# Rank products behind 17 steps of a weight product, and one-hot products without steps between them

## What was changed

The rank products are placed after 17 steps instead of 24. Then 13 steps follow instead of 14. The 36 one-hot products follow each other with no step between them (before, one step stood behind every second of them), and the remaining 34 steps come after the last. ScalarE rounds the first unit's w1 after row block 4 of w3 x w_out instead of 5. The residual of the last quarter of that w1 is subtracted by VectorE, with the other three quarters, and no longer by GpSimd before the gather.

```diff
-    MID = 4 * FC + 6
+    RANK = 2 * FC + 1
+    MID = 3 * FC + 6
...
-        pool.wait_ge(keep.w1_hi_done, DC)
-        nc.gpsimd.tensor_tensor(keep.w1_lo[:, DC - 1, :], keep.w1_raw[:, DC - 1, :], as_f32(keep.w1_hi[:, DC - 1, :]),
-                                ALU.subtract).then_inc(keep.w1_lo_done, 1)
         pool.wait_ge(slots_known, 1)
...
-        for x in steps[:3 * FC]:
+        for x in steps[:RANK]:
             product(*x)
...
-        for x in steps[3 * FC:MID]:
+        for x in steps[RANK:MID]:
             product(*x)
         for n in range(INV):
             inverse(n)
-            if n % 2:
-                product(*steps[MID + n // 2])
-        for x in steps[MID + INV // 2:]:
+        for x in steps[MID:]:
             product(*x)
...
-            if i == FC - 3:
+            if i == FC - 4:
                 act.wait_ge(keep.w1_loaded, 16)
...
-        sp.wait_ge(w1_lo_first, DC - 1)
+        sp.wait_ge(w1_lo_first, DC)
...
-        begin_at(pool, w1_lo_done, DC - 1)
+        begin_at(pool, w1_lo_done, DC)
...
-                            if c < DC - 1:
-                                pe.wait_ge(w1_lo_first, c + 1)
+                            pe.wait_ge(w1_lo_first, c + 1)
...
-        for c in range(DC - 1):
+        for c in range(DC):
             dve.wait_ge(w1_hi_done, c + 1)
```

## The computation

```python
def reference(q, k, v, tau, moe, moe2):
    x = attention(q, k, v, tau)                     # (2304, 512)
    noisy = x @ w_gate + log1p(exp(x @ w_noise)) * noise
    top2 = argpartition(-noisy, 2, axis=1)[:, :2]   # two of 8 experts
    top2_w = softmax_of(noisy at top2)
    for e in range(8):
        for k in range(2):
            mask = top2[:, k] == e
            out[mask] += top2_w[mask, k, None] * (relu(x[mask] @ w1[e]) @ w2[e])
    h = (out @ m_w1) * (out @ m_w2) @ m_w3          # gated block, d_ff 1024
    return h @ m_w_out                              # (2304, 512)
```

## Baseline

| What | Value |
|---|---|
| Profiled execution's own time | 1201.82 us |
| Span of its profile | 1200.1 us |
| TensorE matmul busy | 1157.8 us (96%) |
| VectorE, ScalarE, GpSimd busy | 469.0, 494.6, 470.9 us |
| Mean granted TensorE clock | 0.987 |
| First step of w3 x w_out starts | 349.4 us |
| One-hot flags of both experts written | 359.5 us |
| Rank products start | 366.1 us |
| VectorE starts to read the finished table of slots | 398.7 us |
| Last step of w3 x w_out ends | about 404.7 us |
| Last gathered block of the first unit lands | 410.5 us |

### Profiler output for the unedited kernel

The page is one execution under the profiler, slowest core; times in us unless marked ns, Lnnn a source line. Parts: engine busy times, 40 slices in busy tenths (PEclk is TensorE's granted clock), DMA queues, the critical chain, the costliest instruction groups (busy, mean ns, idle before and its releaser), DMA issues.

```text
span 1200.1 us, 20382 instructions
## 1 busy us (share of the span) xinstructions
PE 1157.8 (96%) x6896; PEld 992.3 (83%) x6896; DVE 469.0 (39%) x1010; ACT 494.6 (41%) x947; POOL 470.9 (39%) x544
## 2 busy tenths in 40 slices
PE   5999999999899899999999999999959999999998
PEld 4677676776687798989899898989859999899997
DVE  6777777877477521212121221212123122231211
ACT  4676776776461343334333433333342122231221
POOL 4767667664230444646454555545441000000000
PEclk9999999999899899999999999999979999999999
DMA  5333433421323643332424242324230201102000
GB/s 174 111 123 107 141 114 129 133 95 59 119 87 128 232 149 115 119 125 101 146 89 139 87 139 96 130 100 126 105 113 1 80 18 61 55 23 79 9 18 27
DMA packets 57234, 120.11 MB, mean 100 GB/s; under 512 B 10032, under 2 KB 18224, under 8 KB 57200
## 3 DMA queue, kind: packets, MB, share of 16 engines
q1 hardware_dynamic: 50400, 97.64, 23.8%
q0 software_dynamic: 6800, 22.03, 5.6%
HBM read 97.89 MB, written 21.76 MB: 100 GB/s over the span
## 4 chain that ended last, share of the span: by engine, by line
PE 69%; DVE 2%; DMA 1%; issue 0%; POOL 0%; ACT 0%; SPq 0%; POOLq 0%; DVEq 0%
PE ps L1179 18%; PE ps L1191 18%; PE ps L1227 17%; PE ps L1241 8%; PE ps L757 2%; PE ps L1159 2%; PE ps L737 2%; PE ps L765 1%; PE ps L1202 1%; PE ps L729 1%; DMA e_x_rows<-x_scratch,e_rows 0%; DMA k_w_raw<-y_scratch 0%; POOL e_x_rows L719 0%; DMA y_scratch<-e_y_sb,e_dest 0%; DVE k_raw L827 0%
## 5 line engine op out<-in xcount | busy, mean ns | idle before, releaser
L1112 POOL TENSOR_TENSOR e_w_lo<-k_w_raw,e_w_hi 128x512 fp32r<-128x512 f32 (+1 forms) x96 | 158.0, 1663 | 58.6 <-ACT e_w_hi L1254 57.7
L1179 PE MATMUL ps<-e_xT_hi,e_w_hi 128*128 128x312 f32 x512 | 157.5, 308 | 0.0
L1179 PE MATMUL ps<-e_xT_lo,e_w_hi 128*128 128x312 f32 x512 | 157.0, 307 | 0.0
L1179 PE MATMUL ps<-e_xT_hi,e_w_lo 128*128 128x312 f32 x512 | 156.8, 306 | 0.0
L1362 DVE SCALAR_TENSOR_TENSOR e_hT_lo<-ps,e_hT_hi 128x312 fp32r<-128x312 f32 x128 | 61.8, 483 | 195.4 <-ACT e_hT_hi L1272 195.4
L504 DVE TENSOR_REDUCE neg_max<-ps 128x1 f32<-128x576 f32 x144 | 108.9, 756 | 63.3 <-PE ps L330 59.0
L1227 PE MATMUL ps<-e_xT_hi,e_w_hi 128*128 128x384 f32 x384 | 129.4, 337 | 1.6 <-DVE e_xT_lo L1380 1.6
L1227 PE MATMUL ps<-e_xT_hi,e_w_lo 128*128 128x384 f32 x384 | 129.2, 337 | 0.0
L1227 PE MATMUL ps<-e_xT_lo,e_w_hi 128*128 128x384 f32 x384 | 129.2, 337 | 0.0
L1191 PE MATMUL ps<-e_w_hi,e_hT_hi 128*128 128x512 f32 (+1 forms) x320 | 128.4, 401 | 0.0
L1191 PE MATMUL ps<-e_w_hi,e_hT_lo 128*128 128x512 f32 (+1 forms) x320 | 125.3, 392 | 0.0
(11 more groups left out here) (207 smaller groups left out, 2319.1 us busy)
## 6 DMA issues: line engine op xcount, KB each, us to landing
k_w_raw<-in_moe_w SPq DMA_DIRECT2D x18, 2048.0 KB, 8.2
a_q_raw<-in_q SPq DMA_DIRECT2D x15, 640.0 KB, 4.5
a_k_raw<-in_k SPq DMA_DIRECT2D x15, 576.0 KB, 5.3
k_w_raw<-y_scratch SPq DMA_DIRECT2D x10, 768.0 KB, 5.3
v_sb<-in_v SPq DMA_DIRECT2D x16, 352.0 KB, 2.9
k_raw<-x_scratch SPq DMA_DIRECT2D x18, 256.0 KB, 2.8
out<-e_x_rows SPq DMA_DIRECT2D x18, 256.0 KB, 2.0
x_scratch<-e_x_rows SPq DMA_DIRECT2D x16, 256.0 KB, 2.4
```

Source lines behind the costliest of these rows:

```text
L1112: nc.gpsimd.tensor_tensor(lo[:, c, :], raw[:, c, :], as_f32(hi[:, c, :]), ALU.subtract).then_inc(lo_sem, 1)
L1179: last = nc.tensor.matmul(ps[:, 2 * (f % 2) + half, 0:HALF], w[:, c, f * P:(f + 1) * P], x[:, c, cols], start=(c == 0 and r == 0), stop=(c ...
```

## A guess before measuring

TensorE's 34 steps behind the one-hots, then the transposes, were to bound the start of the units: up-projection 3.6 us later, about 1.1 us back at even chances, sum +3.0 us, so 1204.6 us, range 1203.2 to 1206.8.

## Timing with the edit

The edit hardly moved the run time (+0.4%).

The changed kernel takes 1205.86 us (median of 8 runs, 1204.65 to 1207.12), the kernel before 1201.59 us (median of 8) in the same comparison. The ratio is 1.004 with a 95% interval of 1.0031 to 1.0048: slower by 4.3 us. The profiled execution took 1205.29 us and its span is 1203.5 us.

What follows compares the result with a forecast made beforehand.

Steps and rivals of the forecast that it cites:

- The gain that went nowhere: Routing stage: table of slots ready near 388.5, 10 us earlier, gather landing near 400; TensorE does not gain from it.
- The earlier rank: Before the one-hots: rank products behind 17 steps run 4.8 us earlier, first one-hot written at 372.2 instead of 377.0.
- The steps were to end at 411.7 us: Behind the one-hots: 34 steps of 0.69 us take 23.3 us, to 411.7; before, the steps ended at 404.7.
- From there to the up-projection it gave 4.5 us: Transposes after the steps: first residual ends after 2.0 us, two more rounds bring 2.5; up-projection near 416.1, 3.6 later.
- even chances that the granted clock would hold: First up-projections, at clock 0.50 before: about 1.1 us comes back if the clock holds, with even chances.
- The clock in the one-hot stretch: Half-idle one-hot stretch on TensorE: a clock that falls there would add 2 us, outside the sum.
- The GpSimd subtraction: Old one-hot stretch of 21.7 us: about 2 us were a VectorE operation delayed beside GpSimd's residual subtraction.

## Afterwards

### Why the forecast of a slower kernel was right

**The main cause.** The change took 18 steps of w3 x w_out (about 0.68 us each, 12 us of TensorE) out of the stretch of the 36 one-hot products and put them behind it, between the finished table of slots and the first unit. The stretch itself became only 5.2 us shorter (from 21.2 to 16.0 us), because VectorE writes a pair of one-hot matrices each 0.44 us, and 36 pairs take it nearly 16 us even with no steps between. With one step put back behind every second one-hot, and all else as in the change, the kernel took 1199.1 us instead of 1205.9: 6.7 us less, against 12 - 5.2 by this account. That kernel was 2.9 us faster than the kernel before, so the other parts of the change help, and the moved steps cost more than the whole loss of 4.3 us.

**The gain that went nowhere.** The prediction said that the table of slots would be ready 10 us earlier and that this would not help. So it was: the table was read at 388.25 instead of 398.73 us. Before, TensorE had only 9 steps left at that point (6.0 us) and then waited 3.4 us for gathered rows. After, it had 34 left (23.8 us), so the gather was out of the chain, and the transposes of the gathered rows started 7.3 us later. With 16 of these 34 steps left out (that kernel lacks part of the sum w3 x w_out), it took 1197.0 us, 8.9 less: they stood on the path that sets the end.

**The earlier rank.** Placing the rank products behind 17 steps instead of 24 brought the first one-hot product 5.3 us forward, 4.7 of it counted from each trace's first step, as the prediction worked out. Without steps between the one-hots this moved work from before them to behind them. With the rank products back behind 24 steps the changed kernel took 1205.6 us, so that part was worth nothing measurable. With the earlier rank kept and the steps put back between the one-hots, TensorE no longer waited for the gather (3.4 us before), and the kernel beat the kernel before by 0.2% (interval 0.1 to 0.3%). How much of that is the earlier rank's was not tried alone.

**The terms that were mis-sized.** The prediction gave 3.0 us (1204.6 us, range 1203.2 to 1206.8), and 4.3 were measured, inside its range. The steps were to end at 411.7 us and ended near 412.1; the prediction's own terms give 412.0, since 34 steps of 0.69 us are 23.5 us and not 23.3. From there to the up-projection it gave 4.5 us; the trace has 5.6. The first round of transpose, copy and residual was sized about right (2.2 us to the next transpose); the second took another 2.1, and the last transpose with its start of the loop 1.3, where the prediction had 2.5 for both together. In it the 0.68 us in which TensorE enters the loop were missing, which did not show before the change.

**The part that was luck.** The prediction gave even chances that the granted clock would hold in the first up-projections. It held: 1.00 instead of 0.50, which gave back 1.0 us between the first and the second unit's up-projection (57.5 us against 58.5). With the steps put back, and with 16 of them left out, it did not hold, and the first unit's up-projection took 29.3 us instead of 27.8. Had it fallen in the changed kernel too, the time would have been about 1207.4 us (an estimate from these figures), above the range: the loss ahead of the units was larger than forecast (5.2 us at the up-projection instead of 3.6), and the clock hid part of it.

**The clock in the one-hot stretch.** The prediction priced a fall there at 2 us, as a possibility outside its sum. It fell: 0.96 on average over the 2.7 us around the wait of 2.04 us before the one-hots, then 0.50 to their end. It cost less. At the lower clock a one-hot product takes 0.444 us (15.99 us / 36), and VectorE writes one each 0.435 us, so both engines were equally slow; the first steps behind it ran at 0.43 us a matmul instead of 0.23. With useless matmuls that held the clock at 1.00 the 34 steps took 0.84 us less, but the useless matmuls lengthened the stretch by 0.6 us, and the kernel was no faster (1206.4 us). The Trainium skill, page "TensorE: Matmul & The Clock Gate", section "HAM oscillation — how this bites in real kernels", tells of a kernel whose waits bring the clock to half rate, so that each burst of matmuls starts slow. The trace agrees on the slow start, with those 0.84 us; that the wait alone brings the fall it does not show, because with the steps put back the same wait of 2.04 us left the clock at 1.00.

**The GpSimd subtraction.** The prediction gave 2 us of the old stretch to a VectorE operation that lasted 2.20 us beside GpSimd's residual subtraction. With the subtraction moved and the steps put back, the stretch from the first one-hot product to the read of the table took 20.3 us instead of 21.2: 0.9 us. TensorE stood idle for only 0.4 us during that delay, because it still had written one-hots and steps to work on. That the move is the reason was not tried alone, and neither was ScalarE's earlier rounding of the first unit's w1.

### What to carry to other kernels

When one engine's program interleaves other useful work with products paced by another engine, that work is cheap there: here 18 steps lengthened the stretch by 4.2 us and took 12 behind it. Taking it out shortens the stretch only down to the other engine's pace, and it comes back at full price wherever the engine has no wait to fill. Before bringing a result forward, count what the in-order engine must still do after it: here 23.8 us of steps stood between an earlier table and the work that uses it. A busy share of 100% at a granted clock of 0.50 can hide time that a full clock would leave for other work (a one-hot product took 0.444 us here, and 0.21 between steps at full clock), so read both columns together.

### What the hardware showed unexpectedly

TensorE's granted clock stayed at 0.50 for 15.5 us in which the records show it busy without a gap (72 matmuls of 0.222 us, 128x96 in fp32), and it rose only when the 128x512 matmuls had come. With one useful step or two useless matmuls to every two one-hot products it stayed at 1.00, although the kernel with the steps put back had the same 2.04 us wait before the first one-hot. With the rank products back behind 24 steps that wait was 1.4 us, and the clock fell all the same: 0.97 over the first 3.2 us of the one-hots, 0.50 over the next 12.7.

A fallen clock also moved about: the stretch from the first transposes to the up-projection took 5.6 us both in the changed kernel and with the steps put back, yet the first up-projections ran at 1.00 in the one and at 0.52 in the other, a difference of 1.5 us in that stage alone (27.77 against 29.28 us). What decides between the two is not shown.
